# Part of the first expert's row transposes inside the last attention tile, and a new VectorE order behind it

**Trace summary.** How to read it: one execution, slowest core, us unless ns; L and a number is a source line. 1 busy time by engine, 2 the same in 40 slices (tenths; PEclk the granted TensorE clock), 3 DMA queues, 4 the chain that set the end, 5 groups by cost and what they waited for, 6 DMA issues and landing times.

```text
span 1051.9 us, 15275 instructions
## 1 busy us (share of the span) xinstructions
PE 1009.8 (96%) x6390; PEld 897.5 (85%) x6390; DVE 448.0 (43%) x916; ACT 334.2 (32%) x605; POOL 276.4 (26%) x162
## 2 busy tenths in 40 slices
PE   4999787889999999999999999999999999999998
PEld 3877676889999999999999998888888888888887
DVE  7899875332222222222322225644434444344332
ACT  6665442122221212222222214433333333333332
POOL 1004553645234160707052344201102002010000
PEclk9999887989999999999999999999999999999999
DMA  9998525342314141413333043201102011010000
GB/s 351 403 408 304 183 88 207 111 170 94 124 50 147 46 147 49 162 56 109 109 106 114 23 147 98 60 16 46 46 1 75 16 45 46 1 60 0 31 1 31
DMA packets 33481, 112.47 MB, mean 107 GB/s; under 512 B 4352, under 2 KB 17792, under 8 KB 28672
## 3 DMA queue, kind: packets, MB, share of 16 engines
q0 software_dynamic: 10032, 60.56, 16.2%
q1 hardware_dynamic: 23376, 50.88, 13.7%
HBM read 76.82 MB, written 34.60 MB: 106 GB/s over the span
## 4 chain that ended last, share of the span: by engine, by line
PE 86%; DVE 7%; issue 3%; ACT 2%; another core or an unknown queue 1%; DMA 1%; POOL 1%; SPq 0%; POOLq 0%; DVEq 0%; ACTq 0%
PE bank L1009 21%; PE bank L1059 19%; PE bank L1071 19%; PE bank L1034 18%; PE bank L991 2%; DVE am L1253 1%; DVE ft L1209 1%; PE bank L898 1%; PE bank L907 1%; PE bank L1030 1%; PE bank L949 1%; PE bank L1029 1%; PE bank L927 1%; PE bank L1046 1%
## 5 line engine op out<-in xcount | busy, mean ns | idle before, releaser
L1439 DVE SCALAR_TENSOR_TENSOR g_lo<-bank,g_hi 128x384 fp32r<-128x384 f32 x128 | 71.3, 557 | 330.2 <-ACT g_hi L686 323.7
L1034 PE MATMUL bank<-slots,g_hi 128*128 128x384 f32 x768 | 196.3, 336 | 0.0
L1071 PE MATMUL bank<-g_hi,slots 128*128 128x512 f32 x576 | 192.7, 389 | 0.0
L686 ACT ACTIVATE g_hi<-bank 128x384 fp32r<-128x384 f32 (+1 forms) x128 | 66.3, 518 | 363.2 <-PE bank L1030 186.8
L1009 PE MATMUL bank<-dx_hi,slots 128*128 128x448 f32 (+1 forms) x768 | 174.2, 362 | 2.0 <-DVE dx_lo L1431 1.2
L1059 PE MATMUL bank<-dx_hi,slots 128*128 128x512 f32 x576 | 148.6, 393 | 0.6 <-DVE dx_lo L1626 0.6
L1009 PEld LDWEIGHTS bank<-dx_hi,slots 128*128 128x128 f32 x768 | 138.8, 192 | 9.0 <-DVE dx_lo L1431 1.6
L1034 PEld LDWEIGHTS bank<-slots,g_hi 128*128 128x128 f32 x768 | 139.4, 188 | 2.5 <-DVE d_out L1609 0.2
L1034 PE MATMUL bank<-slots,g_lo 128*128 128x384 f32 x384 | 128.9, 336 | 0.0
L1071 PEld LDWEIGHTS bank<-g_hi,slots 128*128 128x128 f32 x576 | 108.1, 188 | 22.5
L1059 PEld LDWEIGHTS bank<-dx_hi,slots 128*128 128x128 f32 x576 | 106.5, 188 | 22.1 <-issue 0.9
(11 more groups left out here) (138 smaller groups left out, 1125.3 us busy)
## 6 DMA issues: line engine op xcount, KB each, us to landing
raw_w<-w_all POOLq DMA_DIRECT2D x20, 1536.0 KB, 6.6
qk<-qk_t SPq DMA_DIRECT2D x11, 1024.0 KB, 7.5
expert_rows<-raw_w POOLq DMA_DIRECT2D x6, 1536.0 KB, 10.4
xg<-expert_rows SPq DMA_DIRECT2D x16, 576.0 KB, 4.2
expert_outs<-d_out SPq DMA_DIRECT2D x48, 192.0 KB, 2.0
vt<-v_pad SPq DMA_DIRECT2D x12, 512.0 KB, 9.4
ft<-f_t SPq DMA_DIRECT2D x11, 512.0 KB, 6.3
out<-d_out SPq DMA_DIRECT2D x18, 256.0 KB, 2.1
```

The source lines that it names most:

```text
L686: nc.scalar.activation(g_hi[:, s % 2, 0:n], pDH[s % 2][:, 0:n], ACT.Relu).then_inc(m_hhi, 1)
L1034: done = mm(pD[j][:, 0:D], g_part[:, s % 2, first:first + P], w_part, start=c == 0 and q == 0, stop=c == FK - 1 and q == 2)
L1071: done = mm(pD[j][:, :], slots[:, at:at + P], g_part[:, s % 2, :], start=c == 0 and n == 0, stop=c == FC - 1 and n == 2)
L1439: done = vec.scalar_tensor_tensor(g_lo[:, s % 2, 0:whole], pDH[s % 2][:, 0:whole], 0.0, g_hi[:, s % 2, 0:whole].bitcast(F32), ALU.max, ALU ...
```

**Starting point.**

| what | us |
|---|---|
| three runs | 1041.31, 1043.64, 1045.44 |
| their median | 1043.64 |
| the profiled execution, whole | 1053.73 |
| its span from first to last instruction | 1051.9 |
| TensorE busy in it | 1009.8 |
| VectorE busy | 448.0 |
| ScalarE busy | 334.2 |
| GpSimd busy | 276.4 |

**Task.**

```python
# 1. attention with a decaying state, per sequence and head
f = 1.0 / (1.0 + np.exp(-f_logit))
for t in range(S):
    state = f[:, :, t, :, None] * state + np.einsum('bhd,bhe->bhde', k[:, :, t], v[:, :, t])
    y[:, :, t] = np.einsum('bhd,bhde->bhe', q[:, :, t], state)
# 2. each token goes to 2 of 8 experts
noisy_logits = x @ w_gate + np.log1p(np.exp(x @ w_noise)) * noise
top2 = np.argpartition(-noisy_logits, 2, axis=1)[:, :2]      # weights: softmax over the two
out[mask] += top2_w[mask, k, None] * (np.maximum(x[mask] @ w1[e], 0.0) @ w2[e])
# 3. a dense layer on all tokens
h = x @ w_in
out = (h - np.tanh(h)) @ w_out
```

**Change tried.** Two of the four `m_rows(0, j)`, with their `m_x_high` and `m_x_low`, move into tile 23: on TensorE between `gates(22)` and `within(23)`, on ScalarE ahead of `keep_yT(23)`, on VectorE ahead of `keep_scores(23)`. The fourth weight quarter (`first_w_low(3)`) moves from tile 23 to behind the last `m_x_low(0, j)`. On VectorE each step of the last group's chain moves one place up against the `m_h_low` steps, and on TensorE `ranks(LAST, LAST)` goes ahead of `m_up_chunk(3)`.

```diff
-FIRST_W_LOW = {21: (0,), 22: (1,), 23: (2, 3)}
+FIRST_W_LOW = {21: (0,), 22: (1,), 23: (2,)}
+ROWS_WITHIN = 2
...
@@ ScalarE, attention(i), ahead of keep_yT(i)
+                if i == NT - 1:
+                    for j in range(ROWS_WITHIN):
+                        m_x_high(0, j)
...
@@ ScalarE, after the tiles
-            for j in range(M_TILES[0]):
+            for j in range(ROWS_WITHIN, M_TILES[0]):
                 m_x_high(0, j)
...
@@ TensorE, within(i)
                 pe.wait_ge(masked, 2 * i + 2)
+                if i == NT - 1:
+                    for j in range(ROWS_WITHIN):
+                        m_rows(0, j)
...
@@ TensorE, after the tiles
-            pe.wait_ge(masked, 2 * NT)
-            for j in range(M_TILES[0]):
+            for j in range(ROWS_WITHIN, M_TILES[0]):
                 m_rows(0, j)
...
             for c in range(FK):
+                if c == RANKS_STEP:
+                    ranks(LAST, LAST, pDX[0]).then_inc(rank_ps, 1)
                 if c + 2 < FK:
                     m_up_chunk(c + 2)
-                if c == RANKS_STEP:
-                    ranks(LAST, LAST, pDX[0]).then_inc(rank_ps, 1)
                 m_down_chunk(c)
...
@@ VectorE, after the tiles
+            for j in range(ROWS_WITHIN):
+                m_x_low(0, j)
             keep_scores(NT - 1)
-            for j in range(M_TILES[0]):
+            for j in range(ROWS_WITHIN, M_TILES[0]):
                 m_x_low(0, j)
+            first_w_low(3)
+            route_first(LAST, LAST)
             m_h_low(0)
-            route_first(LAST, LAST)
+            route_second(LAST, LAST)
             m_h_low(1)
-            route_second(LAST, LAST)
-            m_h_low(2)
             dve.wait_ge(rank_ps, 1)
             keep_ranks(LAST, LAST, pDX[0])
             route_places(LAST, LAST)
+            m_h_low(2)
+            route_rows(LAST, LAST)
             m_h_low(3)
-            route_rows(LAST, LAST)
```

**Effect.** New time over old: 0.9954, so close to no change.

Six runs of the changed kernel had a median of 1038.96 us (1037.99 to 1039.87) against 1043.4 us before: a ratio of 0.9954, 95% interval 0.9943 to 0.9965. That is 4.4 us (3.7 to 5.9 by the interval), inside the range and with the sign forecast, but more than three times the 1.3 us of the sum.

The account below looks back on a forecast made before the run. TensorE, busy 1009.8 of 1051.9 us, bounds the kernel; only its waits or low clock can be won. A's 0.5 plus E's 0.8 give 1.3 us, 1043.64 to 1042.3 us; range 1038.0 to 1045.5.

Parts of the forecast that it names:

- rival 4: Low-clock stretches in the seam or at 220 us change by themselves; widens the range by about 1.5 us each side.
- A: Seam: two row transposes move into tile 23, saving time behind gates(23); +1.7 to 0.0 us, 0.5 us arriving at 182.5.
- B: Tile 23: part 0's rows, needed earlier, land in time with 0.6 us or more margin; costs nothing.
- C: VectorE: the fourth weight quarter leaves tile 23, where it held up only an unneeded logits copy; worth nothing.
- D: VectorE's chain and the ranks: ranks 1.83 us earlier, scatters and part 1's rows 2.9 us earlier, not reaching TensorE directly.
- E: Idle 3.84 us before part 1: earlier row transfers shorten the stall at the rare-code branch; 0.8 us, bounds 0 to 1.9.
- Rival 2: VectorE's new order delays m_h_low(0); up chunk 2 waits 1.0 us, low clock may return: 1048.1 us, chance 0.10.
- Rival 1: Change pays nothing: A at its lower end, branch stall fixed after TensorE's last product; 1043.6 us, chance 0.25.
- rival 3: Idle time before part 1 follows the rows' landing, so D arrives in full; 6.9 us won, 1036.7 us, chance 0.08.

Follow-up runs that it names:

- second profile: The kernel before, unchanged, profiled once more for the comparison; that execution took 1043.51 us with a span of 1041.7 us.
- rows_only: Changed kernel with weight quarter, VectorE's chain and ranks as before, so only the two row transposes move; 1039.3 us against 1043.87.
- first profile: The kernel before, unchanged, in the profiled execution the prediction was read from; 1053.73 us with a span of 1051.9 us.
- quarter_only: Kernel before with only the fourth weight quarter moved behind the last m_x_low; 1040.89 us against 1044.56.
- chain_only: Kernel before with only VectorE's chain and TensorE's ranks moved up, rows and quarter untouched; 1041.41 us, ratio 0.9977.
- no_branch: Kernel before without the branch over the code for rare inputs, on all five engines; 1039.31 us, ratio 0.995.
- load2_late: Kernel before with SP issuing the rows of part 2 only after part 1's first transposes; 1041.13 us, ratio 0.9974.

**Why the prediction came out so.**

The sign and the range were right, the size was not: 1.3 us against 4.4. The measured time is inside the range by 1 us, and only thanks to the 1.5 us of rival 4: the forecast's own 0.5 to 3.5 us do not reach 4.4. That is partly luck. Point by point:

- **A, the rows in tile 23** (0.5 us). This is the term that failed. "No idle time of TensorE shows there that they could fill" is wrong even for the profile that it was read from: there TensorE stands still for 3.87 us ahead of `transpose_y(23)`, behind which the wait of `gates(23)` is hidden. What ScalarE waited for until 166.46 no row of that profile says; `within(23)` had started at 162.15.

```profile
167.11 1.11 PE L927 MATMUL bank<-cst,yT 128*128 128x128 f32 x4 [3.87 <-ACT yT L611]
```

  In the second profile this wait is 0.70 us, and the one of `gates(23)` is 1.06 us. The moved transposes cost 0.84 us and a wait of 0.69 in the tile and took those 1.06 us away, and 2.5 us fewer lie behind `gates(23)`, so the head start at up chunk 0 was 1.9 us, above A's upper bound of 1.7. The second half of the step failed too: the head start was not halved on the way to the middle of part 0, but the clock was up in the up chunks, which gave as much again. Measured by `rows_only` against the second profile of before: 1.9 + 2.6 = 4.5 us.
- **B, rows in time** (no cost). Wrong by a little: the rows landed at 156.64, and TensorE waited 0.69 us inside the tile. The 4.2 us to landing was good (152.32 + 4.2 = 156.5); the place in time of TensorE was not, for the same reason as in A.
- **C, the quarter** (nothing). Wrong: the copy behind it is waited for, except in the first profile, where it was done (165.35) long before `gates(23)` (168.16). Alone the move is worth 3.7 us (`quarter_only`).
- **D, the chain** (2.9 us earlier). Right: SP issues part 1's rows 6.87 us before the end of part 0 (187.11 to 193.98) instead of 3.77 (193.03 to 196.80), 3.1 us earlier, and as much in `chain_only`. The ranks start 1.83 us earlier against down chunk 0, as forecast.
- **E, the stall at the branch** (0.8 us, at most 1.9). Right in its mechanism: branch and transfers, shown by `no_branch` and `load2_late`. Too small: 2.1 us, above its upper bound of 1.9, which was a guess that the stall could at most halve. It did halve, from 4.18 us in the second profile. That "no row shows the fetch itself" was not so: the branch's row (206.2, 5.19 us) and a packet on the instruction queue 2.54 us behind it are in the first profile too.
- **Rival 2, VectorE's order.** It came true in its smallest form: 0.44 us ahead of up chunk 2, at full clock, as its condition said (1.0 forecast). The low clock that would have made it dear did not come back.
- **Rival 1** fell with `chain_only` and `load2_late`, **rival 3** with `chain_only`, where the rows had landed 2.79 us before TensorE was through with part 0 and 2.19 us of idle time stayed. **Rival 4**, the low stretches that change by themselves, should have been part of the forecast and not of the width: 1.9 of the 5.9 us between the profiles are the faster up chunks. Its working has a slip that changes nothing: 0.5 to 3.5 us won, 1.5 us wider on both sides, is 1038.6 to 1044.6, not 1038.5 to 1044.

Errors ran both ways: A, C and E were priced too low, and B and rival 2 took back 0.69 and 0.44 us of it.

**What to carry to other kernels.**

Before costing a seam, look at two profiles of the same kernel: an unusual execution can hide one wait behind another, longer one. Ask for the branch's own row and for the DMA view's queues in short windows before calling an idle time unexplained; here both were in the first profile. Where TensorE has gaps and runs at its low clock, small fillers can be worth more than their own length: here the head start was 1.9 us and the up chunks behind it gave 1.9 to 2.6 more. And a branch over rarely used code is a place to keep transfers away from.

**What I had not expected of the hardware.**

- The idle time at a taken branch on TensorE was 1.97 to 2.29 us in the eight kernels (nine profiles) whose row transfers were done or held back, and 3.84 to 4.18 us in the three (four profiles) in which they ran. Without the branch it was 0.30 us, ended by a landing. The branch's own row was 3.29 to 3.65 us against 5.19 to 5.53, of which the last 1.5 us of part 0 hide a part; a 16 KB packet on an instruction queue started 0.92 to 1.12 us after it against 2.54 to 2.74.
- In the seam the low clock lasted 10.2 us (158.9 to 169.1) in the second profile of before and 3.4 us (163.8 to 167.2) in the one without the wait of 1.06 us, and was absent in five of the eight profiles with transposes in tile 23, at the same work. It was absent in one and 3.4 us long in the other of two executions of the same changed kernel.
